# Two layers of experts on one core: which rows the third pass leaves to the fourth

### Which function is being tuned?

```python
# x: (2, 3584, 192) -> a short convolution with softmaxed taps, then two layers of experts
# layer 1: N = 7168 tokens, E = 8 experts, D = 192, F = 1024, the best 2 experts of each token
for e in range(E):
    for k in range(2):
        mask = top2[:, k] == e
        h = np.maximum(x[mask] @ w1[e], 0.0)
        out[mask] += top2_w[mask, k, None] * (h @ w2[e])
# layer 2: the same shapes, the best expert alone, its output scaled by its probability
for e in range(E):
    mask = expert_idx == e
    out[mask] = gate_w[mask, None] * (np.maximum(x[mask] @ w1[e], 0.0) @ w2[e])
```

### What was edited?

The count of an expert's rows in pass 2 is cut to whole groups of 256 (`T`) instead of 128, at least one, so that pass 2 has no half tile; what lies beyond goes to `carried` and pass 3. The marks of pass 3's list begin one tile earlier (9), in the tile that has part 2 of `place`, so `LIST[2]` becomes 11 and `STEPS` 12.

```diff
-        MARK = (COUNT[0] + 2, COUNT[1] + 3, COUNT[2] + 3)
+        MARK = (COUNT[0] + 2, COUNT[1] + 3, COUNT[2] + 2)
...
-        LEAST = (2 * S // T, 2 * S // T, (S - E * (P - 1) + T - 1) // T)
+        LEAST = (2 * S // T, 2 * S // T, (S - E * (T - 1) + T - 1) // T)
...
                 if p == C + 1:
                     step(v.tensor_tensor(count_sb[:, 1, :], count_sb[:, 1, :], carried[:, :], ALU.add))
-                parts(halves[:, :], count_sb[:, 1, :], P, -1 if p == C else 1)
                 if p == C:
-                    step(v.tensor_scalar(room[:, :], halves[:, :], float(P), None, ALU.mult))
+                    parts(tiles_f[:, :], count_sb[:, 1, :], T, -1)
+                    step(v.tensor_scalar(halves[:, :], tiles_f[:, :], float(SUB), None, ALU.mult))
+                    step(v.tensor_scalar(room[:, :], tiles_f[:, :], float(T), None, ALU.mult))
+                else:
+                    parts(halves[:, :], count_sb[:, 1, :], P)
+                if p == C:
                     step(v.tensor_tensor(carried[:, :], count_sb[:, 1, :], room[:, :], ALU.subtract))
                     step(v.tensor_scalar(carried[:, :], carried[:, :], 0.0, None, ALU.max))
                 parts(tiles_f[:, :], halves[:, :], SUB)
```

### Where does the old version spend its time?

One profiled execution on the slowest core, in us unless ns is written; L12 is line 12 of the kernel. 1 busy time (PEld: TensorE's weight loads), 2 busy tenths in 40 slices (PEclk: granted clock), 3 DMA queues, 4 the chain that ended last, 5 costly groups with the idle time before them and its releaser, 6 DMA issues.

```text
span 1111.8 us, 30055 instructions
## 1 busy us (share of the span) xinstructions
PE 1045.0 (94%) x7699; PEld 975.4 (88%) x7700; DVE 792.2 (71%) x1437; ACT 562.5 (51%) x1199; POOL 478.2 (43%) x515
## 2 busy tenths in 40 slices
PE   3998899999999999999999999999889889999996
PEld 3778799889999999999999899998779879999996
DVE  8998999999588655456566776554768966565663
ACT  2345345545634435445666444444774645555652
POOL 1000455656454444444444444444434535444551
PEclk9999899999999999999999999999999899999999
DMA  8449232342332232444564423326895735443420
GB/s 261 131 121 263 84 117 86 107 124 95 95 116 79 85 99 81 125 147 139 182 193 122 125 60 106 100 79 167 285 222 141 186 95 148 134 128 111 112 76 17
DMA packets 103578, 143.02 MB, mean 129 GB/s; under 512 B 27245, under 2 KB 81853, under 8 KB 103276
## 3 DMA queue, kind: packets, MB, share of 16 engines
q1 hardware_dynamic: 84700, 99.74, 31.6%
q0 software_dynamic: 18832, 42.74, 13.1%
HBM read 110.74 MB, written 34.40 MB: 131 GB/s over the span
## 4 chain that ended last, share of the span: by engine, by line
PE 74%; DVE 10%; issue 6%; DMA 5%; ACT 1%; DVEq 1%; SPq 1%; POOL 1%; POOLq 0%; ACTq 0%
PE ps_y L2074 18%; PE ps_y L2080 9%; PE ps_h L2011 7%; PE ps_h L2015 6%; PE ps_h L2012 6%; PE ps_h L2018 6%; PE ps_h L1999 4%; PE ps_h L1829 3%; DMA out_dram<-y,write_now 2%; PE ps_x L1988 2%; PE ps_y L2101 2%; PE ps_x L1989 2%; DVE h_lo L1167 1%; DMA row<-in_moe_w_dram 1%; PE ps_route L1933 1%
## 5 line engine op out<-in xcount | busy, mean ns | idle before, releaser
L2074 PE MATMUL ps_y<-w_hl,h_hi 128*128 128x400 f32 (+1 forms) x1296 | 357.9, 360 | 2.6 <-ACT h_hi L1639 1.4
L1167 DVE SCALAR_TENSOR_TENSOR h_lo<-ps_h,h_hi 128x512 fp32r<-128x512 f32 x392 | 250.7, 685 | 140.7 <-ACT h_hi L1639 135.6
L1639 ACT ACTIVATE h_hi<-ps_h 128x512 fp32r<-128x512 f32 x358 | 196.3, 596 | 213.2 <-PE ps_h L1999 139.7
L2080 PE MATMUL ps_y<-w_hl,h_lo 128*128 128x200 f32 (+1 forms) x1296 | 283.5, 259 | 1.8 <-DVE h_lo L1167 1.8
L2074 PEld LDWEIGHTS ps_y<-w_hl,h_hi 128*128 128x128 f32 x1296 | 235.9, 188 | 3.6 <-issue 1.8
L2080 PEld LDWEIGHTS ps_y<-w_hl,h_lo 128*128 128x128 f32 x1296 | 227.2, 191 | 4.0 <-DVE h_lo L1167 3.9
L625 POOL DMA_INDIRECT row<-x_rows,read_now x126 | 141.9, 1127 | 184.3 <-issue 157.9
L2011 PE MATMUL ps_h<-xa_hi,w1a_hi 128*128 128x256 f32 x648 | 197.0, 304 | 5.2 <-issue 3.2
L2015 PE MATMUL ps_h<-xa_lo,w1a_hi 128*128 128x256 f32 x648 | 184.9, 285 | 0.6 <-DVE xa_lo L1146 0.6
L2012 PE MATMUL ps_h<-xa_hi,w1a_lo 128*128 128x256 f32 x648 | 183.8, 284 | 0.0
L2018 PE MATMUL ps_h<-xb_hh,w1b_hl 128*128 128x256 f32 x648 | 182.8, 282 | 0.0
(11 more groups left out here) (270 smaller groups left out, 1667.9 us busy)
## 6 DMA issues: line engine op xcount, KB each, us to landing
w_raw<-in_moe_w_dram SPq DMA_DIRECT2D x32, 768.0 KB
w1a_raw<-in_moe_w_dram SPq DMA_DIRECT2D x32, 512.0 KB, 3.5
w1b_raw<-in_moe_w_dram SPq DMA_DIRECT2D x64, 256.0 KB
x_pad<-in_x_dram SPq DMA_DIRECT2D x2, 2688.0 KB, 10.4
x_rows<-tok SPq DMA_DIRECT2D x7, 512.0 KB, 3.3
x_rows<-tok SPq DMA_DIRECT2D x14, 256.0 KB
scaled_rows<-tok SPq DMA_DIRECT2D x14, 256.0 KB
scaled_rows<-tok SPq DMA_DIRECT2D x4, 896.0 KB, 8.2
```

The costliest lines, as they stand in the source:

```text
L1167: nc.vector.scalar_tensor_tensor(out=h_lo[:, i * GF:(i + 1) * GF, :], in0=ps_h[:, i, :].rearrange("p (f t) -> p f t", f=GF), scalar=0.0, i ...
L1639: act.activation(h_hi[:, i * GF:(i + 1) * GF, :], ps_h[:, i, :].rearrange("p (f t) -> p f t", f=GF), ACT.Relu).then_inc(h_hi_ready, 1)
L2074: nc.tensor.matmul(first, h_hi[:, i, cols], both_w, start=(i == 0), stop=False)
L2080: last = nc.tensor.matmul(second, h_lo[:, i, cols], high_w, start=False, stop=(i == FC - 1))
```

### How fast was the old version?

| | |
|---|---|
| time, median of 3 (lowest to highest) | 1111.03 us (1110.06 to 1115.53) |
| the profiled execution: its time, its span | 1113.51 us, 1111.8 us |
| TensorE busy (matmul) | 1045.0 us, 94% |
| VectorE, ScalarE, GpSimd busy | 792.2, 562.5, 478.2 us |
| the chain that ended last | TensorE 74%, VectorE 10%, DMA 5% |
| tiles in pass 2 | 14: ten full, four half |
| tiles in pass 3 | 20: sixteen full, four half |

### Faster or slower?

Run time went up by 1.1%.

The changed kernel took 1124.76 us (median of 4, 1121.43 to 1126.23) where the kernel before, run beside it, took 1112.41 us: a ratio of 1.0108 with a 95% interval of 1.0083 to 1.0132, slower by 1.1%. The time lies at the upper edge of the forecast range. The kernel did become slower, clear of the noise, but by less than the 2% from which "faster" and "slower" are counted here; by that measure the case held likeliest, "same", is the one that came.

A forecast was written before the change was run, and what follows sets the result against it. The prediction took TensorE to bound the kernel nearly everywhere; 1111 - 27 (third pass) + 16 (carried rows) + 12 (border) = 1112, with likelier errors upward 1113 us, range 1102 to 1125.

The forecast's parts named there:

- same: Outcome for the whole kernel's time, neither faster nor slower by the 2% counted here: chance 0.40.
- The count of the tiles: Third pass: 11 full tiles, no half one; three experts carry 128 rows more into the last pass.
- The shrinking of the third pass: Third pass loses three tiles; 11 tiles at 12.1 us instead of 160.0 us in all, 27 us less.
- The rival: Third pass, single-tile experts: weight loads and y rows collide, only 18 us less, time 1121 us; slower had chance 0.35.
- the forecast 133 us: Third pass after the change: 11 tiles at 12.1 us each.
- The carried rows: Last pass: two group ends become half tiles, one half tile a full one; 16 us more.
- The border: Between third and last pass: finding, listing, gather and transposes of the first rows stand bare; 12 us net more.
- The 2.8 us: Last pass's first rows: TensorE's wait for them in the kernel before, 2.8 us.
- The clock's term: Border of third and last pass: 3 us more at a lower granted clock.
- The idle time: Border of third and last pass: 11 to 12 us idle, estimated from finding, listing and gather.
- The forecast sum: Whole kernel: 1111 - 27 + 16 + 12 = 1112 us, set at 1113 because the likelier errors pointed upward.

### Why was the prediction right in its parts and low in its sum?

**The main cause.** The third pass became 27.7 us shorter, and of that the rows carried to the fourth pass took back 16.5; the 11 us left were more than used up at the border between the two. From the last low result (`y_lo` on ScalarE, which ends a tile) of the third pass to that of the fourth's first tile it is 28.4 us instead of 11.9. The fourth pass's list is made at step 11, and the third pass's last tile is number 10, so finding, listing, the last store of shares, the gather and the transposes ran with TensorE waiting 12.3 us for the rows, and then 6.9 us of products ran at a granted clock of 0.50. That a late list alone is enough was shown on the kernel before: with all rows in their old tiles and the list put behind the last one, it took 1124.57 us against 1110.66, as much slower (1.0108) as the change itself.

**The count of the tiles: right.** It was read from the profile that three experts would carry a group of 128 and that the third pass would have 11 full tiles, the fourth seventeen full and five half. That is what ran.

**The shrinking of the third pass: right in size, in part by luck.** 27 us less were forecast, because weight loads would keep the tiles long, and 27.7 measured. The rival, that weight loads and y rows collide in experts with one tile and leave only 18, is not seen with loads of 7 columns: ScalarE's wait for a first load was 0.95 us there. It came when the y rows were loaded 14 columns at a time: with that alone added to the change, tiles 1 to 3 took 50.7 us instead of 36.6. The average hid one tile, though. Tile 9 took 17.4 us: VectorE's marks stood ahead of the low parts of the expert's inner values (`h_lo`), for which TensorE waited 2.7 us, and the granted clock fell to 0.80. With the marks one tile later the pass took 124.5 us, some 36 less than before; so what brought it near the forecast 133 was mostly the marks, and not the weights that had been named.

**The carried rows: right.** 16 us more were forecast for the fourth pass, and its tiles after the first took 16.5 more.

**The border: the step that was mis-sized.** The forecast took 11 to 12 us of idle TensorE and 3 us for a lower clock, less the 2.8 us that TensorE waits for those rows in the kernel before: 12 us net, where 16.5 were measured. The 2.8 us were taken off a stretch that does not hold them. In the kernel before, that wait ends at 914.92 us, within the third pass's last tile, which it helps to make as long as 11.9 us (the prediction read that tile as long for its chain of small steps); it was already in the 160.0 us that were to shrink, so it was counted twice. The products that find the list's rows, 1.8 us of them behind the last low result, and 0.6 us of waits for the first tile's splits had no term. The clock's term, on the other hand, was too high: 6.24 us of products at 0.50 cost about 3.1 us, as forecast, but the kernel before loses some 1.5 us in the same way at the same place (2.92 us of products at 0.50), so that only about 1.6 are new. With the idle 12.3 us these make some 16 of the 16.5.

The idle time was of the forecast size, 12.3 us, but in part by luck, since it holds a wait that the forecast had not named. The last quarter of the shares is stored at the same step as the list, behind a load of weights that itself waits for VectorE: GpSimd began 3.5 us after the list was written, on that store. With the shares stored two steps earlier it began on the list, TensorE waited 9.8 us, and the border was 25.6 us instead of 28.4.

**The end: a term left out.** The last expert's last tile is full now, with two scatters behind it instead of one, and the stretch after the last low result grew from 8.8 to 10.9 us.

**The marks: not priced at all.** The sum took it for granted that listing one step earlier helps. With the rows moved but the marks one tile later, as they were, the kernel took 1117.3 us, a ratio of 1.0050 (1.0032 to 1.0068) where the whole change has 1.0108 (1.0083 to 1.0132); with the earlier marks alone the kernel before did not change (0.999). The move of the marks is harmless with fourteen tiles and costs half of the loss with eleven, by a longer tile 9 and by the list overtaking the shares' store; the two runs show that it costs, and the traces show through what, but no run kept the marks early and took both effects away. With the marks behind `h_lo` TensorE's wait fell from 2.7 to 0.3 us, yet the clock still fell, to 0.88 over the tile, and the gather still began on the shares' store; the kernel took 1121.32 us, a ratio of 1.0102.

The forecast sum stood 1 us above the kernel before; 4.5 us more at the border, 2.1 at the end and 0.5 ahead of the third pass bring it close to the 7.9 of the traces. Another 4.5 us between the medians come from executions that left no trace and stay open.

### What carries over to other kernels?

Taking tiles out of a stage also takes away the cover under which the next stage is prepared: count the preparing steps against the tiles that are left before counting the tiles saved. A step that falls behind the last tile brings along everything bound to its number, here a store of 3.5 KB that no sum of big terms would have listed. Moving preparation earlier helps only where the engine that does it has time left; on an engine that is busy 23.7 of 28 us, as VectorE is here, the same work lands in front of something that TensorE needs.

### What did the hardware show that was not expected?

The store of one quarter of the shares, 3.5 KB, took 3.23 us from issue to landing when it was sent 2.3 us behind a load of 768 KB of weights from the same engine. The Trainium skill ("DMA: Bandwidth & Descriptors", Queues, rings and completion order) says that a transfer's semaphore increment lands only after every earlier write of that DMA engine; the trace fits this, but the load's part is the smaller one. In the same trace the third quarter was sent at 882.31 us, when no load was moving, and its packets were through by 883.8 us, 1.5 us later; those of the last quarter were through by about 898.4, 2.2 us after it was sent. So the load accounts for some 0.7 us of the 3.23 by the packets; when the third quarter landed is not in the trace. What delays the store more is that SyncE sends it only after that load, at 896.23 us, and the load waits for VectorE's split of the weights before it (892.11 to 893.86).

In tile 9 of the whole change TensorE waited 1.7 and 2.7 us in short order and the mean granted clock of the tile was 0.80; with the rows moved and the marks one tile later it waited 1.7 and 0.3 us and the clock stayed at 1.00. The difference between the two tiles, 17.4 against 12.6 us, is about twice the difference between the waits: some 2.4 us are waits, and 2.4 are products at the lower clock (12.99 us busy against 10.57). The waits alone do not decide it. With the marks behind `h_lo` they were 1.7 and 0.3 us as well, and yet the clock stood at 0.50 for some 3 us of the tile (0.88 on average, 12.14 us busy). What made the difference between these two is open.
